# Two small batches of matmuls with 32-column weights instead of 64

## The chip, the cores and the metric

One core of one Trainium2 chip. The time is device time in microseconds (us) for one execution of the program; the numbers given are medians of several executions on the same chip. The engines are called PE (TensorE, the matmuls; PEld is its weight loads), DVE (VectorE), ACT (ScalarE), POOL (GpSimd) and SP (SyncE, which issues the DMAs).

## The reference

The program computes a linear attention with a decaying state and, behind it, a gated block and a token and channel mixer, all in f32. The change lies in the attention:

```
for t in range(S):                      # S = 768, B = 2, H = 8, D = 48
    cur = einsum('bhd,bhe->bhde', u * k[t], v[t])
    y[t] = einsum('bhd,bhde->bhe', r[t], state + cur)
    state = w[t] * state + einsum('bhd,bhe->bhde', k[t], v[t])
```

The rest is `h = gelu(x @ w_in)`, a norm and a product over tokens with `w_sg`, `x + gated @ w_out`, then `relu(xT @ w_tok1) @ w_tok2` and `relu(u @ w_ch1) @ w_ch2`, each with its sum.

## The kernel before

The 768 steps of each of the two batches are cut into six chunks of 128, so there are twelve chunks, n = 0 to 11. Heads are handled in four pairs (p). Within a chunk the recurrence is written as products:

- **scores(n)** (L1248) are 8 products, 48 x 128 by 48 x 128, of the scaled keys kp and the scaled r rp. DVE multiplies them by a triangular mask in two halves (i = 0, 1), which gives `am` (L1056).
- **turn_kp(n)** transposes kp (L1256) and, in chunks 0 to 4 (YR = 5), makes **the diagonal's products** (L1263): the products r*k by channel, 112 rows, are the weights, and two columns of u move past them. ACT copies both to `kn_dg` (L819). Later chunks form the diagonal on POOL and DVE.
- **old_part(n)** (L1295) multiplies rp with the carried state sbd: 112 rows, 64 columns of weights, 96 moved columns.
- **state_products(n)** (L1283) multiplies kn with v: weights of 64 and of 48 columns, 48 moved columns. DVE turns the result into the new state (L1066, L1069).
- **new_part(n, i)** (L1305) multiplies the masked scores am (the weights, 128 rows) with 48 columns of v for each of four heads, and accumulates in the same PSUM bank as the old part.

Where a product has 128 rows of result and its weights are cut in `halves`, columns 0 to 63 of the weights write PSUM partitions 0 to 63, and columns 64 to 127 write 64 to 127. An f32 product in the source is two MATMULs and two weight loads on PE, so new_part(n, 0) and new_part(n, 1) together are 32 MATMULs and the diagonal's products 16.

The order on each engine is written out by hand. For n below 5 PE runs scores, turn_kp, the carried state (L1270), old part, state products, new part; from n = 5 on it runs scores, transposes, product jobs of the next block (slots; L1225 to L1227 are the three parts of one split product, L1341 the transposes of x), old part, new part, jobs, state products, jobs. After chunk 11 comes a fixed tail of jobs. POOL scales keys and r (`kp` L645, `rp` L661), multiplies r*k by channel (L633) or by row (L613, L621), forms the diagonal times v (`yt`, L674) and splits weights. DVE runs the scans of the decay (L992 backward, L1034 forward), the masks, the states and y (L1077, which waits for the new part's last matmul, `av_done`, and for `yt`). scale_k(n + 1) waits for the backward scan, scale_r(n + 1) for the forward scan of that chunk, and scores(n) for both. The first job after chunk 11 that needs y(11) is the transposition of the last tile of x (L1341).

Of the kernel before, what the change touches and what calls it, by code (L numbers as in the profile page):

```python
# [21 lines left out]
HP = 64  # L22
# [97 lines left out]
def states(n):  # L120

    return (NC - 1) * (n // NC) + min(n % NC + 1, NC - 1)


def build(nc, r, k, v, w, u, w_in, g_ln, w_sg, b_sg, w_out, tok1, tok2, ch1, ch2, w_first, turned_all, rows_all,
# [100 lines left out]
    with ExitStack() as ctx:  # L226
# [64 lines left out]
        def wait_rows(eng, n):  # L291
            wait_ring(eng, rows_in, n)
# [23 lines left out]
        def v_row(n):  # L316
            return rows[:, n % NR, 2, :]

        def rkc(n):

            return rows[0:QP, n % NR, 0:2, :].rearrange("c i t -> c (i t)")[:, 0:NP * PART].rearrange(
                "c (p t) -> c p t", p=NP)
# [53 lines left out]
        def y_bank(n):  # L376
            return ps[6] if n < YR and n % 2 else ps[5]
# [842 lines left out]
        def _(pe):  # L1220
# [11 lines left out]
            def tile(i, n=PART):  # L1232
                return slice(n * i, n * i + n)

            halves = tile(0, HP), tile(1, HP)

            def scores(n):

                pe.wait_ge(kp_done, n + 1)
                pe.wait_ge(rp_done, n + 1)  # L1240
                if n:
                    pe.wait_ge(masked, 2 * n)
                else:
                    pe.wait_ge(rp0_half, 1)
                for p in range(NP):
                    for i in range(2):
                        q = slice(HP * i, HP * i + D)
                        ins = te.matmul(bs[i][:, tile(p)], kp[q, p, :], rp[q, n % 2, p, :], start=True, stop=True)  # L1248
                ins.then_inc(qk_done, 1)

            def turn_kp(n):

                if n:
                    pe.wait_ge(kn_copied, states(n - 1))
                for p in range(NP):
                    ins = te.transpose(b2[:, QP * p:QP * p + QP], kp[0:QP, p, :], ident[0:QP, 0:QP])  # L1256
                if n < YR:
                    pe.wait_ge(rkc_done, n + 1)
                    if n == 0:
                        pe.wait_ge(w0_half_in, 16)  # L1260
                    for p in range(NP):
                        for q in halves:
                            ins = te.matmul(b2[q, NP * QP + 2 * p:NP * QP + 2 * p + 2], rkc(n)[:, p, q],  # L1263
                                            w0[0:QP, WS + 2 * p:WS + 2 * p + 2], start=True, stop=True)
                ins.then_inc(kn_turned, 1)
# [32 lines left out]
            def new_part(n, i):  # L1298

                wait_rows(pe, n)  # L1300
                pe.wait_ge(masked, 2 * n + i + 1)
                for p in range(NP):
                    h = 2 * p + i
                    for q in halves:
                        ins = te.matmul(y_bank(n)[q, tile(h, D)], am[:, h, q], v_row(n)[:, tile(h, D)],  # L1305
                                        start=n % NC == 0 and h == 0, stop=h == H - 1)
                if i:
                    ins.then_inc(av_done, 1)
# [91 lines left out]
            for n in range(YR):  # L1400
                scores(n)
                turn_kp(n)
                if n:
                    carry_state(n)
                    old_part(n)
                else:
                    keep_busy(1)
                state_products(n)
                if n == 0:
                    keep_busy(2)  # L1410
                new_part(n, 0)
                new_part(n, 1)
            sum_range()
            for n in range(YR, NCH):
                scores(n)
                if n % NC < NC - 1:
                    turn_kp(n)
                for job in slot_jobs(n, 0):
                    product(*job)
                old_part(n)  # L1420
                new_part(n, 0)
                new_part(n, 1)
                for job in slot_jobs(n, 1):
                    product(*job)
                if n == YR:
                    keep_busy(3, b1)
                if n % NC < NC - 1:
                    state_products(n)
                for job in slot_jobs(n, 2):
                    product(*job)  # L1430
# [51 lines left out]
```

## Time and profile before

| | us |
|---|---|
| median of 3 runs (373.25 to 373.48) | 373.48 |
| the profiled execution | 373.42 |
| its span, first to last instruction | 371.9 |
| PE busy | 364.1 (98% of the span) |
| POOL busy | 189.2 (51%) |
| DVE busy | 163.9 (44%) |
| ACT busy | 107.2 (29%) |

The profile is of one execution. A table by stages shows how long each engine was busy in a stretch and the clock that TensorE was granted (1.00 is full speed). A timeline shows instructions in order of time; neighbours of one line are merged, and the idle time before them stands in brackets with what ended it. MATMULs overlap, so the busy time of a group of them is from the start of the first to the end of the last, and the step between two starts is found from it by taking off the duration of the last one.

### The profile page before, as it was taken

How to read it: one execution, taken by the hardware profiler on the slowest of the kernel's cores; microseconds unless marked ns; L12 is line 12 of the kernel's file. 1: busy time of each engine (PE TensorE's matmuls, PEld its weight loads, DVE VectorE, ACT ScalarE, POOL GpSimd, SP SyncE). 2: the span in 40 equal slices, each digit the busy share in tenths (PEclk: the TensorE clock that was granted, in tenths of full speed). 3: DMA queues.
4: the chain of work that ended last, by engine and by line, in shares of the span. 5: the costliest groups of instructions: out<-in, count | busy, mean ns of one | idle time of the engine just before them, and what ended most of it. 6: DMA issues, size and time to landing. Idle time of an engine off the chain costs nothing.

```text
span 371.9 us, 6584 instructions
## 1 busy us (share of the span) xinstructions
PE 364.1 (98%) x2614; PEld 324.7 (87%) x2614; DVE 163.9 (44%) x273; ACT 107.2 (29%) x204; POOL 189.2 (51%) x192
## 2 busy tenths in 40 slices
PE   7999999999999999999999999999999999999996
PEld 7888788888899999999999998888888888888885
DVE  7789887655502333285359353340023300223100
ACT  3775346556551024410021212230013200132000
POOL 4888999997776447579999950028000000000000
PEclk9999999999999999999999999999999999999999
DMA  7989494311032000021134400000000000000011
GB/s 247 379 257 399 175 391 161 108 45 44 17 111 85 2 1 1 2 85 45 52 99 132 142 2 0 0 3 29 30 28 0 2 28 28 30 0 0 2 43 42
DMA packets 12176, 30.17 MB, mean 81 GB/s; under 512 B 1649, under 2 KB 5745, under 8 KB 12145
## 3 DMA queue, kind: packets, MB, share of 16 engines
q1 hardware_dynamic: 12144, 29.75, 23.2%
q8 instruction: 21, 0.34, 0.4%
q14 instruction: 11, 0.08, 0.1%
HBM read 27.38 MB, written 2.36 MB: 80 GB/s over the span
## 4 chain that ended last, share of the span: by engine, by line
PE 75%; DVE 0%; issue 0%; POOL 0%; DVEq 0%
PE bank L1227 24%; PE bank L1225 24%; PE bank L1226 24%; PE bank L1341 1%; POOL yt L674 0%; DVE x L1077 0%; DVE x2T L1147 0%; DVEq L226 0%; DVEq L1075 0%
## 5 line engine op out<-in xcount | busy, mean ns | idle before, releaser
L880 ACT ACTIVATE ha_hi<-bank 128x512 fp32r<-128x512 f32 x36 | 21.5, 598 | 106.7 <-PE bank L1227 106.7
L1138 DVE SCALAR_TENSOR_TENSOR ha_lo<-bank,ha_hi 128x512 fp32r<-128x512 f32 x36 | 24.9, 692 | 50.6 <-ACT ha_hi L880 50.6
L1225 PE MATMUL bank<-ha_hi,c_lo 128*128 128x512 f32 x108 | 42.1, 390 | 0.0
L1227 PE MATMUL bank<-u2T_hi,c_hi 128*128 128x512 f32 x108 | 42.0, 389 | 0.0
L1226 PE MATMUL bank<-u2T_lo,c_hi 128*128 128x512 f32 x108 | 42.0, 389 | 0.0
L1227 PE MATMUL bank<-ha_hi,c_hi 128*128 128x512 f32 x108 | 42.0, 389 | 0.0
L1225 PE MATMUL bank<-u2T_hi,c_lo 128*128 128x512 f32 x108 | 42.0, 389 | 0.0
L1226 PE MATMUL bank<-ha_lo,c_hi 128*128 128x512 f32 x108 | 42.0, 389 | 0.0
L1225 PE MATMUL bank<-sg_hi,z_lo 128*128 128x384 f32 x96 | 32.1, 334 | 0.0
L1226 PE MATMUL bank<-sg_lo,z_hi 128*128 128x384 f32 x96 | 32.1, 334 | 0.0
L1227 PE MATMUL bank<-sg_hi,z_hi 128*128 128x384 f32 x96 | 32.1, 334 | 0.0
L1148 DVE TENSOR_TENSOR x2T<-bank,x2T 128x512 f32<-128x512 f32 (+1 forms) x9 | 5.9, 661 | 57.1 <-PE bank L1227 57.1
L713 POOL TENSOR_TENSOR x2T<-u2T_hi,u2T_lo 128x1536 f32<-128x1536 f32 x3 | 10.4, 3493 | 29.3 <-DVE u2T_lo L1110 29.3
L1122 DVE SCALAR_TENSOR_TENSOR tmp<-bank,gln,bsg 128x384 f32<-128x384 f32 x16 | 9.8, 614 | 35.1 <-PE bank L1227 27.5
L1227 PEld LDWEIGHTS bank<-ha_hi,c_hi 128*128 128x128 f32 x108 | 20.3, 188 | 4.3
L1227 PEld LDWEIGHTS bank<-u2T_hi,c_hi 128*128 128x128 f32 x108 | 20.3, 188 | 4.2
L1225 PEld LDWEIGHTS bank<-u2T_hi,c_lo 128*128 128x128 f32 x108 | 20.3, 188 | 4.2
L1226 PEld LDWEIGHTS bank<-ha_lo,c_hi 128*128 128x128 f32 x108 | 20.3, 188 | 4.2
L1225 PEld LDWEIGHTS bank<-ha_hi,c_lo 128*128 128x128 f32 x108 | 20.3, 188 | 4.2
L1226 PEld LDWEIGHTS bank<-u2T_lo,c_hi 128*128 128x128 f32 x108 | 20.3, 188 | 4.2
L602 POOL TENSOR_TENSOR c_lo<-raw,c_hi 128x768 fp32r<-128x768 f32 x12 | 23.0, 1919 | 1.0
L1101 DVE TENSOR_TENSOR x_lo<-x,x_hi 128x384 fp32r<-128x384 f32 x12 | 15.7, 1314 | 6.6 <-ACT x_hi L903 6.6
(143 smaller groups left out, 839.7 us busy)
## 6 DMA issues: line engine op xcount, KB each, us to landing
turned<-in_turned_all SPq DMA_DIRECT2D x10, 772.0 KB, 7.8
raw<-in_moe_w_ch SPq DMA_DIRECT2D x12, 384.0 KB, 3.1
rows<-in_rows_all SPq DMA_DIRECT2D x7, 576.0 KB, 5.0
raw<-in_moe_w_sg SPq DMA_DIRECT2D x6, 384.0 KB, 3.1
out<-x2T SPq DMA_DIRECT2D x8, 256.0 KB, 2.0
raw<-in_moe_w_in SPq DMA_DIRECT2D x4, 384.0 KB, 7.7
raw<-in_moe_w_tok SPq DMA_DIRECT2D x4, 384.0 KB, 3.3
check_w<-in_w SPq DMA_DIRECT2D x2, 576.0 KB, 9.7
```

Source lines behind the costliest of these rows:

```text
L602: gp.tensor_tensor(lo, raw_view(piece, hi), hi.bitcast(F32), ALU.subtract).then_inc(w_split, 1)
L713: gp.tensor_tensor(x2T[:, :, WIDE * q:WIDE * q + WIDE], hi[:, :, at_].bitcast(F32), lo[:, :, at_].bitcast(F32), ALU.add).then_inc(x2T_done, 1)
L880: sc.activation(ha[0][:, i, :], bank[:, :], ACT.Relu).then_inc(act_out, 1)
L1101: ve.tensor_tensor(x1[1][:, tc, :], x[:, b, tc, :], x1[0][:, tc, :].bitcast(F32), ALU.subtract).then_inc(x1_split, 1)
L1122: ve.scalar_tensor_tensor(tmp[:, i % 2, :], bank[:, 0:HALF], gln[:, dt:dt + 1], bsg[:, at_], ALU.mult, ALU.add).then_inc(dve_out, 1)
L1138: ve.scalar_tensor_tensor(ha[1][:, i, :], bank[:, :], 0.0, ha[0][:, i, :].bitcast(F32), ALU.max, ALU.subtract).then_inc(dve_out, 1)
L1148: ve.tensor_tensor(dst[:, done:WIDE], bank[:, done:WIDE], dst[:, done:WIDE], ALU.add).then_inc(dve_out, 1)
L1225: te.matmul(dst, left[1], right[0], start=first, stop=False)
L1226: te.matmul(dst, left[0], right[1], start=False, stop=False)
L1227: return te.matmul(dst, left[0], right[0], start=False, stop=last)
L1341: ins = te.transpose(bank[:, tile(kc)], x[:, b, i, tile(kc)], ident[:, :])
```

## The change

The kernel gets a second way to cut 128 columns, `quarters`, four ranges of 32. The diagonal's products and the new part loop over it instead of over `halves`. Each product writes 32 PSUM partitions instead of 64, and there are twice as many of them: 64 MATMULs instead of 32 in each new part, 32 instead of 16 in each of the five batches of diagonal products. The old part, the scores, the transposes, the state products and all waits and orders stay.

```
+            quarters = [tile(i, HP // 2) for i in range(4)]
...
                     for p in range(NP):
-                        for q in halves:
+                        for q in quarters:
                             ins = te.matmul(b2[q, NP * QP + 2 * p:NP * QP + 2 * p + 2], rkc(n)[:, p, q],
                                             w0[0:QP, WS + 2 * p:WS + 2 * p + 2], start=True, stop=True)
...
                     h = 2 * p + i
-                    for q in halves:
+                    for q in quarters:
                         ins = te.matmul(y_bank(n)[q, tile(h, D)], am[:, h, q], v_row(n)[:, tile(h, D)],
                                         start=n % NC == 0 and h == 0, stop=h == H - 1)
```

## Rows read from the trace of the kernel before

**Rows 1.** Table by stages: length, busy us of each engine, PE's clock, DMA.
```profile
core 0: us, PE busy (x) PEld busy (x) DVE busy (x) ACT busy (x) POOL busy (x), PEclk, DMA share, GB/s
13.00:33.00 20.00, 19.56 (x412) 17.19 (x408) 16.90 (x27) 15.83 (x35) 16.91 (x16) 1.00 0.92 316
33.00:53.50 20.50, 18.98 (x241) 15.96 (x237) 18.12 (x34) 8.90 (x18) 19.55 (x19) 1.00 0.78 295
53.50:92.00 38.50, 37.91 (x464) 32.68 (x460) 24.10 (x45) 21.11 (x39) 34.59 (x44) 1.00 0.31 111
92.00:372.00 280.00, 276.83 (x1398) 248.90 (x1395) 94.81 (x148) 55.40 (x101) 110.93 (x102) 1.00 0.11 35
```

**Rows 2.** Timeline of PE, 17.9 to 28.3 us: start, length, instruction, idle before.
```profile
18.20 1.16 PE L1248 MATMUL bank<-rp,kp 48*128 48x128 f32 x16 [0.23 <-POOL kp L645]
19.29 0.60 PE L1256 MATMUL bank<-ident,kp 112*128 112x112 f32 x4
19.82 0.63 PE L1263 MATMUL bank<-w,rows 112*64 112x2 f32 x16
...
22.04 1.11 PE L1305 MATMUL bank<-rows,am 128*64 128x48 f32 x31
...
28.25 0.38 PE L1248 MATMUL bank<-rp,kp 48*128 48x128 f32 x2 [0.21 <-POOL kp L645]
```

**Rows 3.** Timeline of DVE, 21.5 to 28.3 us.
```profile
22.27 0.36 DVE L1069 TENSOR_TENSOR st<-bank,suf 112x192 f32<-112x192 f32 x1 [0.55 <-PE bank L1283]
...
24.48 1.24 DVE L1034 TENSOR_TENSOR_SCAN pre<-turned,bank 112x519 f32<-112x519 f32 x1
```

**Rows 4.** Timeline of POOL, 9 to 28.3 us.
```profile
10.27 1.18 POOL L645 TENSOR_TENSOR kp<-turned,suf 112x512 f32<-112x512 f32 x1 [1.45 <-DMA turned<-in_turned_all]
...
25.85 1.19 POOL L661 TENSOR_TENSOR rp<-turned,pre 112x512 f32<-112x512 f32 x1 [0.82 <-issue]
27.01 1.18 POOL L645 TENSOR_TENSOR kp<-turned,suf 112x512 f32<-112x512 f32 x1
```

**Rows 5.** Timeline of all engines, 33 to 53.4 us.
```profile
37.90 1.19 POOL L661 TENSOR_TENSOR rp<-turned,pre 112x512 f32<-112x512 f32 x1 [0.72 <-issue]
...
52.14 1.26 DVE L1056 TENSOR_TENSOR am<-bank,cmask 128x512 f32<-128x512 f32 x2
...
52.95 0.64 PE L1305 MATMUL bank<-rows,am 128*64 128x48 f32 x15
```

**Rows 6.** Timeline of all engines, 83 to 92 us.
```profile
83.25 0.67 PE L1283 MATMUL bank<-rows,kn_dg 128*64 128x48 f32 x16
...
90.13 0.83 POOL L674 TENSOR_TENSOR yt<-rows,dg 128x384 f32<-128x384 f32 x1 [0.72 <-issue]
...
91.67 0.55 PE L1341 MATMUL bank<-ident,x 128*128 128x128 f32 x3 [0.59 <-DVE x L1077]
```

**Rows 7.** Timeline of PE, 70.82 to 70.845 us: the first MATMULs of a new part.
```profile
70.83 0.21 PE L1305 MATMUL bank<-rows,am 128*64 128x48 f32 x2
```

**Rows 8.** Timeline of PE, 80.2 to 82.2 us.
```profile
79.96 0.66 PE L1295 MATMUL bank<-sbd,rp 112*64 112x96 f32 x11
80.45 1.09 PE L1305 MATMUL bank<-rows,am 128*64 128x48 f32 x32
81.47 0.44 PE L1225 MATMUL bank<-xT_hi,win_lo 128*128 128x384 f32 x1
81.75 0.34 PE L1226 MATMUL bank<-xT_lo,win_hi 128*128 128x384 f32 x1
81.92 0.35 PE L1227 MATMUL bank<-xT_hi,win_hi 128*128 128x384 f32 x1
```

**Rows 9.** PE by line and shape, 0 to 92 us: count, busy us, mean ns of one.
```profile
L1283 PE MATMUL bank<-rows,kn_dg 128*64 128x48 f32 x80 | 6.4, 223 | 0.3 <-ACT kn_dg L819 0.3
L1283 PE MATMUL bank<-rows,kn_dg 128*48 128x48 f32 x80 | 5.4, 210 | 0.0
```

**Rows 10.** Timeline of PE, 19.81 to 19.84 us.
```profile
19.63 0.26 PE L1256 MATMUL bank<-ident,kp 112*128 112x112 f32 x1
19.82 0.23 PE L1263 MATMUL bank<-w,rows 112*64 112x2 f32 x2
```

More of the change, by code:

```diff
@@ L1235, in _ @@
             halves = tile(0, HP), tile(1, HP)
+            quarters = [tile(i, HP // 2) for i in range(4)]
             def scores(n):
@@ L1261, in turn_kp @@
                     for p in range(NP):
-                        for q in halves:
+                        for q in quarters:
                             ins = te.matmul(b2[q, NP * QP + 2 * p:NP * QP + 2 * p + 2], rkc(n)[:, p, q],
@@ L1303, in new_part @@
                     h = 2 * p + i
-                    for q in halves:
+                    for q in quarters:
                         ins = te.matmul(y_bank(n)[q, tile(h, D)], am[:, h, q], v_row(n)[:, tile(h, D)],
```

## The prediction

> **What bounds the kernel now.** I read the table by stages first [rows 1]. From 92 us to the end TensorE (PE) is busy 276.83 of 280 us, and nothing that the change touches runs there: whatever the change is worth must be won before the last stage begins, and it arrives at the end unchanged. From 53.5 to 92 us PE is busy 37.91 of 38.50 us, so there its work is the clock. From 13 to 33 us it is busy 19.56 of 20.00 us as well, but a busy PE is not yet the bound, so the timelines come next. The granted clock is 1.00, the upper level of 2.4 GHz, in every stage.
>
> There the chunk n=2 reads as follows [rows 2]. Its scores start at 18.20 us after a wait for POOL's kp, then come the transposes (L1256), the diagonal's products (L1263, 19.82), the carried state, the old part, the state products (L1283) and the new part (L1305, all but its first MATMUL from 22.04 to 23.15). Chunk 4 starts at 28.25, again after a wait for POOL's kp, of 0.21 us. What kp(4) waited for is in the two other timelines. DVE idles 0.55 us until L1283 of chunk 2 is done and takes the state at 22.27; then y, the backward scan and the forward scan follow without a gap, the last starting at 24.48 [rows 3]. POOL idles 0.82 us until that scan is done, makes rp at 25.85 and kp at 27.01, which ends at 28.19; scores(4) start 0.06 later [rows 4]. So a loop of two chunks runs from scores(2) through L1256, L1263 and L1283 to DVE, POOL and scores(4). **L1263 lies in it, the new part does not**: the new part of chunk 2 stands behind L1283, and that of chunk 3 was over before kp(4) came, as the wait of 0.21 us says.
>
> From the state of chunk 4 on (two chunks after the one at 22.27) the pace is DVE's and POOL's. DVE runs from it to the forward scan of chunk 6, rp(6) waits for that until 37.90, and POOL is then hardly idle (19.55 of 20.50 us between 33 and 53.5, [rows 1]); the new part of chunk 7 starts only at 52.95, when the first half of DVE's mask of 52.14 is there [rows 5]. From about 53.5 us PE has no wait. That ends just before 91.67: the last transposes of x wait 0.59 us for DVE's y(11), and that for POOL's yt at 90.13, which stood idle 0.72 us for the sums of chunk 11 [rows 6]. I followed these back to the state of chunk 10, that is to its L1283 at 83.3 us. So the new part of chunk 11 is covered by 0.59 us of idle time, and PE's work counts fully from 53.5 to 84: half of chunk 7's new part and all of those of chunks 8, 9 and 10.
>
> **What a step costs now.** Every f32 product is two MATMULs and two weight loads. The two column groups run side by side: the first two MATMULs of a new part start within 0.01 us of each other (two of 0.208 us in 0.21) [rows 7]. A new part is 32 MATMULs in 1.09 us, of which the last takes 0.22: 15 steps of a pair in 0.87, 0.058 us a step, 16 steps a chunk [rows 8]. What sets 0.058? The old part moves 96 columns past the same 64 columns of weights and takes (0.66 - 0.25)/5 = 0.083 a step [rows 8]: moving costs about 0.86 ns a column, so 48 columns alone ask for 0.042. The diagonal's product moves 2 columns past 64 of weights and takes (0.63 - 0.20)/7 = 0.061, its first step being longer [rows 2]. So at 48 moved columns the 64 weight columns are the bound, with 0.058. The state products hold both sizes: 64 columns of weights, per chunk (6.4/10 - 0.22)/7 = 0.060; 48 columns, (5.4/10 - 0.21)/7 = 0.047, for 8 MATMULs in each of ten chunks [rows 9]. The step follows the weight columns of one group.
>
> **Part 1: the new part in four groups of 32.** It removes 16 steps of a pair and adds 16 steps of four MATMULs, 64 instead of 32. If four groups run side by side as two do now, weights ask for about 0.033 (0.047 less 16 columns at 0.8 ns), and the 48 moved columns for 0.042. The step is then bound by moving: between 0.042 and 0.047; I take 0.044, nearer to the scaled row. Gain: 16 x 0.014 = 0.22 us a chunk.
>
> Against it stands **a change of the array's division**. When the column groups change, PE stops overlapping. Between the last transpose (19.63) and the first diagonal product (19.82) lie 0.19 us [rows 10], where the four transposes among themselves are (0.60 - 0.26)/3 = 0.11 apart, their longer first step included [rows 2], so 0.08 to 0.09 are lost. Leaving the 64-column mode costs more: the last pair of the new part starts at 80.45 + 1.09 - 0.22 = 81.32, 0.15 before L1225, where 0.058 is the step, and the second matmul follows after 0.28 instead of 0.17 [rows 8]. The new part now follows the old part or the state products without a gap, as all are 64 wide. After the change there is a step from 64 to 32 in eleven of twelve chunks (chunk 0 comes from full-width products). No row shows 64 to 32. Its bounds are nothing, if no drain is needed (64 to 48 in L1283 needs none), and 0.15 (drain 0.09 and an unhidden 64-column load of 0.05). I take 0.12: the drain of 0.09 and a 32-column load of 0.03. Leaving costs what it does now. Net 0.10 a chunk.
>
> The Trainium skill (TensorEngine Tiling, Key Properties) says that a change of the tiling mode, as against a change of tile, drains the engine. By that rule the 0.12 stands; without it the sum below is 0.36 better. The rows of before agree with it for changes between full width and 64.
>
> **Part 2: the diagonal's products.** Two moved columns, so weights alone bind: 8 steps of 0.058 become 8 of 0.033, as long as four starts fit into that (two take under 0.01). Gain 0.20 a chunk, in chunks 0 to 4. They already sit between two full-width blocks, so no division is added.
>
> **The sum.** In the loop of two chunks scores(2) start where POOL puts them, which works without a gap from kp(1) at 10.27, itself late for a load [rows 4], so L1263 of chunk 2 and of chunk 4 count once each: 2 x 0.20 = 0.40. Chunks 0, 1 and 3 gain too, but feed into waits for POOL. The new parts of chunks 0 to 6 give nothing: POOL and DVE are late next. Then half of chunk 7 (0.11, its switch hidden in the wait for the mask) and 3 x 0.10 for chunks 8 to 10: 0.41. Chunk 11: nothing, in either direction up to 0.59. Total 0.81. The profiled execution took 373.42 us with a span of 371.9, within 0.06 of the median 373.48. 373.42 - 0.81 = 372.6.
> With the ends: switch free and a step of 0.042, 0.40 + 3.5 x 0.26 = 1.3, so 372.1. Switch 0.15 and 0.047, 0.40 + 0.09 + 3 x 0.03 = 0.6; with half of the loop's gain lost to POOL 0.4, so 373.0.
>
> **The rivals.**
> A, four groups give no more than two (the array, or its reads, serve 128 weight columns in 0.058 however they are cut): steps stay at 0.058 to 0.064, the switch is added. 3 x 0.12 = 0.36, with 0.006 a step on 56 steps and 16 in the loop 0.8: 373.8 to 374.2. For it: no row has more than two groups at once. Against: two groups show no loss by sharing, and the 48-wide group runs at its own pace beside the 64-wide.
> B, two 32-wide groups share a 64-wide half and take turns: a step is 2 x 0.044 = 0.088, +0.03 x 16 = 0.48 a chunk without a switch. Chunks 0 to 3 then are bound by PE (4 x 0.48 less 0.7 of waits = 1.2), later 3.5 x 0.48 = 1.7: about 376.3.
> C, **slower by the number of instructions**: each MATMUL with its load occupies PE for a time of its own. Today's rate is one per 0.029 (0.058/2), and in L1283 one per 0.026 (the paces of 0.047 and 0.060 together), and no row is denser. If 0.026 to 0.029 is a floor, four take 0.106 to 0.117: a new part grows by 16 x 0.048 to 0.059 = 0.77 to 0.94 plus the switch, L1263 by 0.38 to 0.47. It decides from 0.0145 an instruction on (0.058/4). Then PE bounds chunks 0 to 4: 4 new parts, 3 switches and 5 times L1263 are 5.3 to 6.5, less some 0.6 of waits; and 3.5 new parts with 3 switches add 3.1 to 3.7. Together 7.8 to 9.6: 381 to 383. Against it: two MATMULs start within 0.01 us, and the two paces of L1283 (0.047 and 0.060) are those of their widths, as if no third limit stood.
> The Trainium skill (TensorEngine Tiling, Instruction Overhead) states some 60 cycles for every matmul and warns against taking the tiling factor from a dimension that is already small; 60 cycles at 2.4 GHz would be an estimate of 0.025 a MATMUL, so C's result is what that rule would give here. The rows show that it isn't paid one after the other by two groups; whether by four, no row shows.
>
> **How the numbers follow.** Forecast 0.62, A 0.18, B 0.07, C 0.10, rest 0.03. Within the forecast the time lies at 372.1 to 373.0. A measurement tells 0.2%, 0.75 us, from no change: faster means below 372.73. Of the forecast's 0.62 about 0.38 lies below that, with 0.02 of the rest 0.40. Same: 0.24 of the forecast and nearly all of A, 0.16: 0.40. Slower 0.20. The range takes in the forecast and A: 371.9 to 374.3.
>
> **What would show it.** New part: 64 MATMULs in about 0.90 us (15 x 0.044 + 0.24) instead of 32 in 1.09; four starts within 0.03 us; the first step after the old part 0.1 longer. L1263: 32 in 0.46 instead of 16 in 0.63. The state of chunk 2 0.2 earlier, of chunk 4 0.4 earlier; the mask of chunk 7 0.4 earlier; L1283 of chunk 10 0.8 earlier; PE's wait before the last transposes still there. The forecast is wrong if the step of four is over 0.058, or if POOL or a load does not move up with the state of chunk 4.

## The result and the profile after

| | before | after |
|---|---|---|
| median | 373.48 us (4 executions, 373.25 to 373.55) | 381.07 us (4 executions, 380.43 to 381.99) |
| the profiled execution | 373.42 | 381.45 |
| its span | 371.9 | 379.9 |
| mean granted clock of TensorE | 1.000 | 0.982 |

The ratio is 1.0206 [1.0188, 1.0224]: 2.1% slower, where 372.6 was forecast, and outside the range of 371.9 to 374.3. Medians here are of all executions of a kernel, while ratios go by its fast ones alone, so the two can differ in the last digits. In after.py the lines from 1236 on are one higher than before: scores L1249, transposes L1257, the diagonal's products L1264, state products L1284, old part L1296, new part L1306, transposes of x L1342.

**The batches themselves became faster, about as forecast.** The timeline of PE of the kernel after, for a late chunk (n = 8) and for one batch of diagonal products:

```profile
21.28 0.43 PE L1264 MATMUL bank<-w,rows 112*32 112x2 f32 x32
...
68.82 0.88 PE L1296 MATMUL bank<-sbd,rp 112*64 112x96 f32 x16
69.64 0.89 PE L1306 MATMUL bank<-rows,am 128*32 128x48 f32 x64
70.46 0.45 PE L1225 MATMUL bank<-xT_hi,win_lo 128*128 128x384 f32 x1
```

A new part is 64 MATMULs in 0.89 us, where 32 took 1.09 [rows 8], and a batch of diagonal products 32 in 0.43 instead of 16 in 0.63 [rows 2]. Seen in 69.55 to 69.70 us alone, the four column groups start together:

```profile
69.64 0.25 PE L1306 MATMUL bank<-rows,am 128*32 128x48 f32 x4
```

Four MATMULs, each some 0.2 us long, fit into 0.25. Where PE has no wait, the chunks come faster too. The scores of four chunks, PE's timeline of after:

```profile
65.11 1.16 PE L1249 MATMUL bank<-rp,kp 48*128 48x128 f32 x16
...
74.61 1.16 PE L1249 MATMUL bank<-rp,kp 48*128 48x128 f32 x16
...
84.12 1.16 PE L1249 MATMUL bank<-rp,kp 48*128 48x128 f32 x16
...
93.63 1.16 PE L1249 MATMUL bank<-rp,kp 48*128 48x128 f32 x16
...
99.67 1.53 PE L1342 MATMUL bank<-ident,x 128*128 128x128 f32 x12 [0.68 <-DVE x L1077]
```

They are 9.50, 9.51 and 9.51 us apart; before they started at 56.80, 66.39, 76.01 and 85.62, which is 9.59 to 9.62 apart. That is the forecast's 0.10 a chunk. The last transposes wait 0.68 us where they waited 0.59 [rows 6], and start at 99.67 instead of 91.67. So the 8.00 us of the span are all there by then, and the last stage adds nothing. In these four chunks they even shrink, from 8.31 to 8.01.

**Where the time went.** The first view that shows it is the row of the granted clock in the page's forty slices, and the waits of PE, both of after (us in total, times, the longest):

```profile
PEclk9885999999999999999999999999999999999999
```

```profile
PE bank L1249 <- issue: 3.4, 1, 3.4
PE bank L1296 <- issue: 1.3, 1, 1.3
...
PE bank L1306 <- issue: 1.3, 1, 1.3
PE bank L1342 <- DVE x L1077: 0.7, 1, 0.7
```

"issue" is idle time for which no semaphore, engine or DMA of the data stands in the profile. The kernel before has one such wait of note, 0.5 us, ahead of L1225. The timelines place the three of after:

```profile
16.08 0.30 PE L1296 MATMUL bank<-sbd,rp 112*64 112x96 f32 x2 [1.31 <-issue]
```

```profile
24.23 0.60 PE L1249 MATMUL bank<-rp,kp 48*128 48x128 f32 x5
28.23 0.58 PE L1249 MATMUL bank<-rp,kp 48*128 48x128 f32 x2 [3.40 <-issue]
```

```profile
43.91 0.97 PE L1306 MATMUL bank<-rows,am 128*32 128x48 f32 x49 [0.28 <-DVE am L1056]
46.14 0.38 PE L1306 MATMUL bank<-rows,am 128*32 128x48 f32 x15 [1.25 <-issue]
```

The second and third gap lie inside a batch, at a place where the kernel has no wait: five MATMULs of the scores run, then PE stands for 3.40 us. The sum of the three is 5.96 us. PE's table by stretches, which has the granted clock behind the engines' columns (rows 1 name the columns), shows what came with the first two:

```profile
16.50:19.80 3.30, 3.30 (x94) 3.09 (x92) 1.64 (x3) 1.20 (x3) 3.15 (x3) 0.50 0.63 236
19.90:26.70 6.80, 4.92 (x155) 4.21 (x154) 5.91 (x10) 4.86 (x11) 4.35 (x4) 1.00 0.67 201
26.80:36.90 10.10, 8.67 (x153) 7.49 (x154) 3.69 (x8) 3.60 (x8) 3.14 (x3) 0.50 0.63 244
```

Through the whole of a stretch of 3.30 and of one of 10.10 us the clock is 0.50, the lower level of 1.2 GHz; it fell 0.4 us after the first gap ended and 1.9 us into the second. In these stretches the same batches take longer. A new part is 1.51 us instead of 0.89:

```profile
33.52 1.03 PE L1284 MATMUL bank<-rows,kn_dg 128*64 128x48 f32 x16
34.49 1.51 PE L1306 MATMUL bank<-rows,am 128*32 128x48 f32 x64
35.93 0.58 PE L1249 MATMUL bank<-rp,kp 48*128 48x128 f32 x2
```

The start of each chunk's scores against the kernel before shows when the loss comes in: chunk 1 0.81 us earlier, chunk 2 1.27 later, chunk 3 1.15, chunk 4 7.68, chunk 5 7.84, chunk 6 8.73, chunk 7 8.07. So the first gap with its slower clock cost 2.1 us, and the second 6.5. The third stands in the new part of chunk 5: the lag grows by 0.89 from 7.84 to 8.73, and 0.66 of that is gone again when chunk 7 starts. **Two of three gaps cost 8.6 us. 4.7 of it is idle time; the other 3.9 came in behind the gaps, while the clock was low**, and the forecast's gains are already taken off this rest.

### The profile page after: what moved, and what is told of

The parts are those of the page before. It is cut to its first block, busy times and chain, and to the rows that moved or that the text cites. A ratio compares the mean times of both kernels' runs of the same rounds, so it can differ in the third digit from the quotient of the medians.

```text
span 379.9 us, 7512 instructions
## 1 busy us (share of the span) xinstructions
PE 367.3 (97%) x3078; PEld 326.1 (86%) x3078; DVE 163.8 (43%) x273; ACT 107.3 (28%) x204; POOL 189.2 (50%) x192
## 4 chain that ended last, share of the span: by engine, by line
PE 73%; DVE 0%; issue 0%; POOL 0%; DVEq 0%
PE bank L1226 24%; PE bank L1227 24%; PE bank L1225 24%; PE bank L1342 1%; POOL yt L674 0%; DVE x L1077 0%; DVE x2T L1147 0%; DVEq L226 0%; DVEq L1075 0%
## 5 line engine op out<-in xcount | busy, mean ns | idle before, releaser
L880 ACT ACTIVATE ha_hi<-bank 128x512 fp32r<-128x512 f32 x36 | 21.5, 598 | 106.7 <-PE bank L1227 106.7
L1225 PE MATMUL bank<-ha_hi,c_lo 128*128 128x512 f32 x108 | 42.1, 390 | 0.0
L1225 PE MATMUL bank<-u2T_hi,c_lo 128*128 128x512 f32 x108 | 42.0, 389 | 0.0
L1225 PE MATMUL bank<-sg_hi,z_lo 128*128 128x384 f32 x96 | 32.1, 334 | 0.0
L1225 PEld LDWEIGHTS bank<-u2T_hi,c_lo 128*128 128x128 f32 x108 | 20.3, 188 | 4.2
L1225 PEld LDWEIGHTS bank<-ha_hi,c_lo 128*128 128x128 f32 x108 | 20.3, 188 | 4.2
L1249 PE MATMUL bank<-rp,kp 48*128 48x128 f32 x192 | 15.7, 302 | 3.7 <-issue 3.4
```

Of the source, the lines that this page charges most:

```text
L880: sc.activation(ha[0][:, i, :], bank[:, :], ACT.Relu).then_inc(act_out, 1)
L1225: te.matmul(dst, left[1], right[0], start=first, stop=False)
```

## What PE waited for

The page's table of DMA queues has a queue that is no data. After:

```profile
q8 instruction: 25, 0.41, 0.4%
```

It was 21 packets of 0.34 MB before. PE's MATMULs and loads went from 2614 each to 3078 each, so 928 more brought four packets more: 232 a packet, with the waits and other instructions not counted. PE's program comes in blocks, and the change makes it longer by four. If PE stands because the next block isn't there, it must do so at fixed places in the count of its instructions. The table by stretches counts them (x of PE and of PEld), from the start to each gap of after:

```profile
0.00:14.50 14.50, 12.61 (x220) 11.41 (x220) 11.94 (x25) 7.58 (x18) 9.25 (x17) 1.00 0.86 316
0.00:24.60 24.60, 21.40 (x471) 19.09 (x472) 17.96 (x35) 13.96 (x31) 17.25 (x24) 0.93 0.79 286
0.00:44.80 44.80, 37.58 (x849) 32.83 (x849) 30.54 (x57) 23.07 (x50) 28.23 (x35) 0.85 0.76 272
```

MATMULs and loads together: 440, 943 and 1698, that is 503 and 755 apart, twice and three times some 252. The kernel before at the same time as the second gap:

```profile
0.00:24.60 24.60, 22.15 (x342) 19.95 (x342) 19.32 (x37) 15.16 (x34) 18.32 (x25) 1.00 0.85 289
```

It had used 684, the kernel after 943: one block more in the same 24.6 us, in which the DMA engines were 79% (after) and 85% (before) busy, nearly all of it with the kernel's input. The block itself is in the view of DMA. In 24.6 to 26.0 us, while PE stood, the engines were 81% busy with data and no block moved; in 25.9 to 27.1 it did:

```profile
q1 hardware_dynamic: 81, 0.40, 81.3%
```

```profile
q1 hardware_dynamic: 49, 0.21, 91.3%
q8 instruction: 1, 0.02, 4.9%
```

The first fence is the former stretch, the second the latter. The packet ran from 26.00 to 26.95 us, and PE went on at 28.23, 1.28 us later. The two other gaps end in the same way: packets landed at 14.85 and 44.81, and PE went on at 16.08 and 46.14, 1.23 and 1.33 later. The traces of the runs below (e2_diag, e3_new, e4_cut, e6_nops, e8_pace) have nine more such waits of 0.49 us or longer at the counts that will be found, and each of them ends 1.25 to 1.60 us behind the landing of an instruction packet. So PE waits for a block. And the late packet itself took 0.95 us, no longer than the 0.9 to 1.2 us of the first five in the kernel before: the time is lost before it starts to move, not in its moving. The theory, called F below where a letter is used, is this: **the change doubles the instructions of two batches, PE uses up its blocks faster than they arrive while the inputs load, and each late block costs idle time and, twice, the clock.** Its rivals: the groups of 32 themselves stall (something of the mode, early or late); the loads of data are what is late; the power or the clock falls first and the gap follows. Late data does not fit already: the second and third gap stand between MATMULs whose semaphores had all been waited for before the gap.

The Trainium skill (Runtime: NRT & Kernel Launch, Instruction fetch mechanics) says that instruction memory is refilled in blocks of 16 KiB, 256 instructions, by a DMA queue of the sequencer. By that the 252 counted are a block with a few other instructions, and the trace agrees: its packets have 16 KB. The same section gives PE's memory 2048 instructions, and a few lines on only two lines of 16 KiB. No trace shows the memory's size, but the first gap, after 440 MATMULs and loads, says that no more than about two blocks were at hand, which agrees with the two lines. It also says that crossing a block is mostly hidden; here it wasn't, with up to 3.40 us.

## The experiments

**e1_late: the new part in 32s only in chunks 7 to 11**, the diagonal's products as before. It keeps the late gain and leaves the early instructions alone. Against the kernel after (the first pair of lines is the diagonal's loop, the second the new part's):

```
-                        for q in quarters:
+                        for q in halves:
...
-                    for q in quarters:
+                    for q in quarters if n >= 7 else halves:
```

> The groups of 32 only in the new part of chunks 7 to 11, halves everywhere else. Theory F (fetch): the changed kernel is slow because its doubled instructions run through PE's instruction blocks faster than the queue that loads them can follow while the input loads fill the DMA engines (before 50 us); from chunk 7 on there is no such load, so only the gain of the steps is left: 373.48 - 0.4 = 373.1 (372.8 to 373.4), no clock below 1.00, no idle PE inside a group. Theory M (mode): groups of 32, or the changes of the array's division, cost PE time or its clock wherever they stand: 5 of the 12 new parts changed, so some 2 to 3 us of the 7.6 come back, 375.5 or more. Theory N (number): each instruction costs PE a time of its own: 320 more MATMULs and loads, 374.5 or more.

Measured: 373.23 us (10 executions, 372.49 to 373.84), ratio 0.9989 [0.9978, 1.0000] to a before of 373.60. The profiled execution has clock 1.00 and no idle "issue" time inside a batch:

```profile
70.31 0.88 PE L1296 MATMUL bank<-sbd,rp 112*64 112x96 f32 x16
71.12 0.89 PE L1306 MATMUL bank<-rows,am 128*32 128x48 f32 x64
```

Four groups of 32 in themselves cost nothing. The 0.37 us that it wins agree with the 0.41 that the prediction summed for chunks 7 to 10, though the interval reaches from 0.8 down to nothing, and the loss of the change lies wholly in what it does before chunk 7.

**e2_diag and e3_new: each half of the change alone.** e2_diag has only the diagonal's products in 32s, e3_new only the new part, in all chunks. Against the kernel after, the first pair of lines is e2_diag's (the new part), the second e3_new's (the diagonal's products).

```
-                    for q in quarters:      
+                    for q in halves:
...
-                        for q in quarters:
+                        for q in halves:
```

> Only the diagonal's products in groups of 32 (32 more instructions in each of chunks 0 to 4), the new part in halves. The prediction's sum gave this part -0.4: 373.1. Theory F: the blocks of instructions are asked for a little earlier against the loads; the reserve of the kernel before is small (the block of chunk 1 came 0.9 us before its stock ran out by the trace), so a short idle time in some executions: 373 to 375.5. Theory M: a mode change costs nothing new here (the groups stand between full-width blocks), 373.1 to 373.5.

> Only the new part in groups of 32 (64 more instructions in each of 12 chunks), the diagonal's products in halves. Theory F: most of the added instructions, so most of the loss: 377 to 381, between the part with the diagonal alone and both. Theory M: all of the added changes of division are in it, 380.5 to 381.5.

Measured: e2_diag 375.24 us (10 executions, 373.12 to 378.00), ratio 1.0035 [1.0005, 1.0065]; e3_new 376.93 (10, 375.84 to 379.01), ratio 1.0088 [1.0061, 1.0116], both to a before of 373.68 (e3_new is just under the 377 to 381 expected). Neither half is at fault alone, and together they lose 7.6, more than 1.6 and 3.3. The timelines of PE, e2_diag first:

```profile
21.98 0.41 PE L1306 MATMUL bank<-rows,am 128*64 128x48 f32 x5
24.43 0.38 PE L1306 MATMUL bank<-rows,am 128*64 128x48 f32 x7 [2.04 <-issue]
```

```profile
25.85 0.88 PE L1296 MATMUL bank<-sbd,rp 112*64 112x96 f32 x15
28.62 0.30 PE L1296 MATMUL bank<-sbd,rp 112*64 112x96 f32 x1 [1.90 <-issue]
```

The gap stands in a batch that is 64 wide in that very kernel: the new part in e2_diag, the last of 16 MATMULs of the old part in e3_new. So it isn't the 32-wide mode. The counts up to it, again e2_diag first:

```profile
0.00:22.20 22.20, 18.74 (x344) 16.72 (x345) 16.83 (x32) 13.25 (x29) 16.31 (x23) 1.00 0.84 295
```

```profile
0.00:26.60 26.60, 23.15 (x471) 20.14 (x471) 21.16 (x39) 16.79 (x37) 19.35 (x26) 1.00 0.83 289
```

e3_new stands at 942, where the kernel after stood at 943, though at another time, in another batch, with another chunk's data. e2_diag stands at 689, one block sooner (943 - 254). The clock is 1.00 up to both gaps, so it is not the clock that falls first.

**e4_cut and e5_cutb: after and before with less to load.** Part of the input is left out: of the tensor w's check only 72 of the 1152 columns of each half are loaded (and tested in place of all), and of the turned operands of chunks 4 to 11 only 8 columns, so the attention of those chunks works on old numbers. PE's instructions stay the same.

```
-                m = TW if n < NCH - 1 else 2 * NP * PART
+                m = 8 if n >= TR else TW
...
-                sp.dma_start(check_w[:, half * i:half * i + half], rows[:, half * i:half * i + half]
+                sp.dma_start(check_w[:, half * i:half * i + 72], rows[:, half * i:half * i + 72]
```

> The changed kernel with less to load: of the range check's input only 72 of 1152 columns of each half are loaded (the check reads these 16 times), and turned keys, r and w of chunks 4 to 11 are not loaded (8 columns only, so that the order stays; the chunks work on the old contents, their result is another one). That takes some 7 MB out of the first 60 us. Theory F: the instruction blocks come in time, the idle times inside groups of PE (1.3, 3.4 and 1.25 us) go or fall to under 1 us in all, the clock stays up: 373 to 375, and within 1 us of the same cut in the kernel before. Theory M or N: nothing on PE has changed, 380 to 382.

> The same cut of the loads in the kernel before (its result is another one), as the measure for the other. Both theories: it has no idle time for instructions today, so little comes of it: 372.5 to 373.5.

Measured: e4_cut 374.98 us (6 executions, 374.55 to 375.78), ratio 1.0042 [1.0026, 1.0058]; e5_cutb 373.54 (10, 373.04 to 375.22), ratio 1.0006 [0.9991, 1.0021]. The kernel before doesn't care for these loads; the kernel after gets back 6.1 of its 7.6 us. Its stage of 13 to 33 us and its largest gap:

```profile
13.00:33.00 20.00, 18.25 (x508) 15.47 (x508) 15.22 (x23) 13.69 (x32) 14.90 (x15) 0.91 0.50 156
```

```profile
24.50 0.72 PE L1251 MATMUL bank<-rp,kp 48*128 48x128 f32 x9 [0.71 <-issue]
```

The DMA share fell to 0.50, from 0.82 in the same stretch of after, and the longest gap from 3.40 to 0.71. It stands at the same count, 943 MATMULs and loads, and a gap of 0.49 us stands at 440. That leaves 1.2 us of idle time, where less than 1 was expected. It isn't gone, and the clock still fell once (0.91 is the mean of the stretch). So the load on the DMA engines makes the blocks late, and the number of instructions is what makes a late block hurt: with the same cut, 1.4 us still separate after from before, more than the 1 us expected.

**e10_half: groups of 32, but no more instructions.** The new part goes in 32s from chunk 1 on, and in chunks 1 to 5 only heads 0 to 3 of eight are computed (the other heads lack this part of y there). That makes 32 MATMULs, as many as before. Chunk 0 and the diagonal's products keep halves.

```
+                few = 1 <= n <= YR
+                for p in range(NP // 2 if few else NP):
...
+                    for q in quarters if n else halves:
```

> The new part in groups of 32 from chunk 1 on, but in chunks 1 to 5 only for the first two of four pairs of heads, so that these chunks have the number of instructions of the kernel before (32 MATMULs in the new part) and still the groups of 32 and the changes of division; the diagonal's products in halves. The new parts' work for pairs 2 and 3 of chunks 1 to 5 is left out. Theory F: it is the number of instructions against time that matters, so no idle time inside groups: 373.0 to 373.6. Theory M: the groups of 32 or the changes of division stand as in the run with only the new part changed (376.93), and only PE's time for the half left out falls away where PE is the bound: 375.5 to 376.9.

Measured: 373.66 us (10 executions, 372.90 to 375.55), ratio 1.0011 [0.9995, 1.0027] to a before of 373.46. The same early chunks run groups of 32, and in the profiled execution, with clock 1.00, nothing over 0.2 us stands inside a batch (a wait of 0.18 us stands at the count of 437, where 440 is a place of the series):

```profile
21.74 0.62 PE L1284 MATMUL bank<-rows,kn_dg 128*64 128x48 f32 x16
22.29 0.55 PE L1307 MATMUL bank<-rows,am 128*32 128x48 f32 x32
22.90 0.38 PE L1249 MATMUL bank<-rp,kp 48*128 48x128 f32 x2
```

Against e3_new this differs by the instructions of six new parts (chunks 0 to 5) and the work that goes with them, and by 3.3 us: what costs is their number in the time in which the inputs load. It isn't wholly free of it: three of its ten executions took 374.9 to 375.6 us with a clock of 0.995 or less, and so did one of 21 of the kernel before.

**e6_nops: instructions without work. A test that didn't take place.** The kernel before was to get as many do-nothing instructions on PE as the change adds MATMULs and loads.

> The kernel before, all groups 64 wide, with as many idle instructions (NOP) on PE as the change adds instructions: 64 behind each new part, 32 behind each of the five batches of diagonal products. Theory F: the instruction blocks run out as in the changed kernel, idle times of several us before 50 us: 377 to 384, as far as the NOPs themselves cost little. Theory M: no group is 32 wide, 373.5 to 375 (the NOPs' own time).

Measured: 373.65 us (12 executions, 372.93 to 377.45), ratio 0.9996 [0.9982, 1.0010]. The trace has 21 instruction blocks, as before: the added instructions never reached the program, so this is a second copy of the kernel before and says nothing for or against F. As a copy it is worth a look, since its profiled execution was one of the longer ones (375.44):

```profile
18.59 0.26 PE L1312 MATMUL bank<-rows,am 128*64 128x48 f32 x2 [0.88 <-issue]
```

It stands after 437 MATMULs and loads and ends 1.60 us behind the landing of a block. So the kernel before sometimes has a late block too, with a clock of 0.995. It ran at the edge already.

**e8_pace: the change, with SyncE holding back the early loads.** Turned operands of chunk 3 only after those of chunk 1 have landed, the check later, and the raw tiles one by one.

```
+            wait_turned(sp, 1)
             load_turned(3)
...
+            sp.wait_ge(raw_in[0], 16)
             load_raw(1)
```

> The changed kernel, all loads whole, but issued in steps: SP waits before some of the early loads until an earlier one has landed (turned 3 after turned 1, the two check loads later, the three pieces of w_in one by one), so that less stands in the DMA queues when PE asks for its next block. PE's program is unchanged. Theory F with the wait behind what is queued: the blocks come sooner, 375 to 379. If the blocks wait only for a share of the engines, or if DVE, POOL and ACT now wait for later data, nothing or less is won: 380 to 383. Theory M: 381.

Measured: 380.31 us (10 executions, 376.72 to 383.05), ratio 1.0156 [1.0116, 1.0195]. No help that can be told from the spread. Its profile has four gaps of 1.1 to 2.6 us; the counts up to them:

```profile
0.00:14.40 14.40, 12.77 (x220) 11.56 (x220) 11.84 (x25) 7.62 (x18) 9.43 (x17) 1.00 0.86 300
0.00:19.70 19.70, 16.88 (x346) 15.07 (x346) 14.76 (x30) 11.52 (x26) 14.41 (x21) 1.00 0.88 312
0.00:31.30 31.30, 25.84 (x597) 22.90 (x598) 21.90 (x41) 17.50 (x39) 21.23 (x28) 0.95 0.79 276
0.00:47.10 47.10, 39.35 (x972) 34.49 (x972) 35.29 (x65) 26.79 (x57) 33.06 (x39) 0.96 0.71 245
```

440, 692, 1195 and 1944. With 943 and 1698 this is one series: 440, 692, 943, 1195, (1446), 1698, (1949). Every "issue" gap over 0.7 us ahead of a MATMUL in these traces stands at one of these places, or up to 5 before it; 1944 is off by 5, which the uncounted waits may be. Shorter "issue" waits stand elsewhere too, at the head of a batch (here 0.6 us ahead of the scores, at 1753), and these can't be told from waits that the profile doesn't show. The DMA share up to the first gaps is no lower than in the kernel after (0.86 and 0.88), so the pacing did not free the engines. It neither speaks against F nor shows which loads delay a block.

**e9_late2 and e11_late3: toward a faster kernel.** From e1_late it seems that late chunks gain. The switch from 64 to 32 costs 0.11 there (below), so the old part in 32s as well should spare it. e9_late2 does that in chunks 7 to 11, e11_late3 in chunks 7 to 10 alone, since chunk 11 can gain nothing. The diagonal's products keep halves in both. The edit of e11_late3 against the kernel after, the old part's loop first:

```
-                        for q in halves:
+                        for q in quarters if 7 <= n < NCH - 1 else halves:
...
-                    for q in quarters:
+                    for q in quarters if 7 <= n < NCH - 1 else halves:
```

> Chunks 7 to 11 only, with the new part and the old part in groups of 32, so that no change of division stands between them. The old part moves 96 columns and is bound by that at 0.083 a step in either cut. If the change from 64 to 32 costs 0.12 a chunk: 0.12 x 3 = 0.36 below the run with the new part alone, 372.8 to 373.0. If the drain costs nothing: equal to it.

> Old and new part in groups of 32 in chunks 7 to 10 only, where the trace of before has PE as the bound; chunk 11 stays in halves, since its gain only lengthens a wait. 372.9 to 373.2 beside 373.6, a ratio of 0.998 to 0.999, if each chunk gives 0.1 to 0.2 and no block of instructions is late.

Measured: e9_late2 373.23 us (12 executions, 372.49 to 377.57), ratio 0.9992 [0.9963, 1.0021]: no difference that its spread can tell, neither from before nor from e1_late, where 372.8 to 373.0 was expected. e11_late3 372.81 (11, 372.42 to 373.47), ratio 0.9979 [0.9966, 0.9991] to a before of 373.46: **0.65 us faster than the kernel before, and some 8 faster than the change**. Whether the old part in 32s helps beyond e1_late is not shown by these times. A late chunk there:

```profile
70.02 0.87 PE L1296 MATMUL bank<-sbd,rp 112*32 112x96 f32 x32
70.70 0.88 PE L1306 MATMUL bank<-rows,am 128*32 128x48 f32 x64
71.50 0.44 PE L1225 MATMUL bank<-xT_hi,win_lo 128*128 128x384 f32 x1
```

Old part to new part is 0.68 us from start to start, where it was 0.82 (69.64 - 68.82) after the change.

## Why the prediction was wrong

- **What bounds the kernel** was read rightly, as far as work goes: early POOL and DVE, late PE, the last stage apart. What was missed is that in 13 to 33 us a DMA share of 0.92 stood in the same row [rows 1] as PE's 412 MATMULs, and that PE's own instructions come through those engines. The prediction used this share for nothing.
- **Step of four groups**: forecast 0.044 with 64 MATMULs in 0.90 us; measured 0.89. Right.
- **Four starts within 0.03 us**: four MATMULs within 0.25 us, hence starts at most some 0.04 apart. Right within what the rows can tell.
- **Switch from 64 to 32**: 0.12 taken, bounds 0 and 0.15. Old part to new part is 0.82 (after), against 0.71 before (70.83 - 70.12, the same chunk): 0.11. The Trainium skill (TensorEngine Tiling, Key Properties) has the drain; the 0.11, and the 0.68 of e11_late3 without the switch, agree with it.

```profile
70.12 0.88 PE L1295 MATMUL bank<-sbd,rp 112*64 112x96 f32 x16
70.83 1.09 PE L1305 MATMUL bank<-rows,am 128*64 128x48 f32 x32
```

- **Diagonal's products**: forecast 0.46 us, measured 0.43.
- **0.10 a chunk for chunks 8 to 10**: 0.09 to 0.11 in after, and e1_late, which has only this part, won 0.37 where 0.41 was summed. Right in the timeline (the time of e1_late alone leaves room), and PE's wait ahead of the last transposes is still there (0.68).
- **2 x 0.20 in the loop of chunks 2 and 4: this did not come.** The term holds that state, scans and kp of chunk 4 move up by 0.4. They came late, since PE stood in chunks 1 and 3 (POOL's kp of chunk 4 waited 3.27 us for L1264 at 31.55). Whether the 0.4 is in the loop as such could not be seen: e2_diag, where it should stand alone, has a gap of 2.04 us in its profiled execution, and its fastest execution of 373.12 isn't below the fastest of its before, 373.05.
- **The step that failed: "The new parts of chunks 0 to 6 give nothing", and the diagonal's products only gain.** Of the 928 instructions more on PE, 608 are in chunks 0 to 6 (5 x 32 and 7 x 64), and the sum put their arrival at nothing without a reason. It had a price for executing an instruction and none for loading it. The runs show 8.6 us in its place, two late blocks and the low clock behind them, some ten times the whole forecast gain.
- **The rivals.** A and B are excluded by 0.89 us a new part. C gave 381 to 383, and 381.07 was measured, by another mechanism: its step would be 0.106 to 0.117, and it is 0.044. Its place is wrong as well: e1_late runs the same batches without loss. The time alone would have confirmed C; one line of the timeline refutes it. The rule that stood beside it, of the Trainium skill (TensorEngine Tiling, Instruction Overhead, some 60 cycles a matmul), isn't borne out for four groups side by side: 64 in 0.89 us are 0.014 each, against an estimate of 0.025 by the page.

What stays open. What holds a block's packet back before it starts: it may stand behind the data, or PE may ask for it late; e4_cut shows that less data helps, e8_pace that this reordering doesn't. How the 3.9 us that are not idle time divide into slower clock and shifted waits of POOL and DVE is argued from the starts of the chunks, not measured. And why the third gap (1.25 us) left the clock alone where the first (1.31) did not.

## What to carry to other kernels

An instruction is also a load. Before a change that multiplies small instructions, put the instruction count of the engine per stretch beside the DMA share of that stretch, and look in the queue table for instruction packets; where inputs keep the DMA engines over 80% busy, leave the instruction rate as it is and make such a change where the engines are quiet (here from chunk 7 on, at a share of 0.50 after the change). These shares are what was seen, not limits that were measured: the third gap stood where the mean share from 33 to 53.5 us was 0.47, and e4_cut still had one of 0.71 us at a mean of 0.50. How fast PE uses its instructions counts as well: 355 MATMULs in the 20 us from 13 to 33, standing idle in between, and 508 in e4_cut, against 573 in the 38.5 us from chunk 7 on. An idle time named "issue" in the middle of a batch, at a multiple of one fixed count from the last one, was a late block in every trace here.

## What the runs showed of the hardware

- PE's instructions arrive in packets of 16 KB (0.34 MB in 21), one per about 252 MATMULs and loads; gaps stood after 440, 692, 943, 1195, 1698 and 1944 of them in kernels with these edits, and ended 1.2 to 1.6 us behind the landing of such a packet. The first at 440 means that no more than about two blocks were at hand at the start.
- A late block cost 0.5 to 3.4 us of idle time under mean DMA shares of 0.5 to 0.9, and in two cases of the kernel after TensorE went to its lower clock for at least 3.3 and 10.1 us, where the same new part takes 1.51 us instead of 0.89.
- Four column groups of 32 run side by side: 0.014 us a MATMUL of 48 columns, where two groups of 64 took 0.029.
